# First attention set: rounded parts of q, k and v by transfers into places of later weights, x split out of PSUM, and the first halves of two batches first

**Trace summary.** How to read it: one execution, slowest core, us unless ns; L and a number is a source line. 1 busy time by engine, 2 the same in 40 slices (tenths; PEclk the granted TensorE clock), 3 DMA queues, 4 the chain that set the end, 5 groups by cost and what they waited for, 6 DMA issues and landing times.

```text
span 1031.8 us, 17526 instructions
## 1 busy us (share of the span) xinstructions
PE 996.2 (97%) x6249; PEld 914.2 (89%) x6249; DVE 572.4 (55%) x1461; ACT 477.7 (46%) x1103; POOL 558.7 (54%) x548
## 2 busy tenths in 40 slices
PE   3679999999999999999999999999999999999998
PEld 2578999999999999999999998888888888888898
DVE  6698855655665566566656356552533525243345
ACT  6756765655665665666654242431312304132222
POOL 5778866677776777776775445632414214231322
PEclk9999999999999999999999999999999999999999
DMA  5683242232332332232421244011001101100010
GB/s 175 219 304 90 61 115 70 60 113 72 86 98 70 99 96 66 78 99 62 118 73 37 72 164 186 0 41 42 1 1 41 41 0 41 41 0 0 20 42 21
DMA packets 42683, 77.74 MB, mean 75 GB/s; under 512 B 4528, under 2 KB 25072, under 8 KB 42608
## 3 DMA queue, kind: packets, MB, share of 16 engines
q1 hardware_dynamic: 41456, 72.57, 22.7%
q0 software_dynamic: 1152, 4.19, 1.3%
HBM read 62.97 MB, written 13.78 MB: 74 GB/s over the span
## 4 chain that ended last, share of the span: by engine, by line
PE 91%; DVE 5%; issue 2%; ACT 1%; DMA 1%; POOL 1%; DVEq 0%
PE ps_u L668 29%; PE ps_u L654 28%; PE ps_s L668 10%; PE ps_s L654 10%; PE ps_t L609 4%; PE ps_s L594 3%; PE ps_o L634 2%; PE ps_s L596 2%; PE ps_o L630 2%; DVE w_lo L931 1%; PE ps_o L623 1%; DVE rden L858 1%; DVE pt L864 1%; DVE g_tmp L887 0%; DMA w_raw<-w 0%
## 5 line engine op out<-in xcount | busy, mean ns | idle before, releaser
L1022 POOL TENSOR_TENSOR g_lo<-g_tmp,g_hi 128x288 fp32r<-128x288 f32 (+3 forms) x208 | 199.4, 965 | 342.6 <-ACT g_hi L772 342.1
L668 PE MATMUL ps_u<-g_hi,w_hi 128*128 128x288 f32 (+3 forms) x672 | 214.4, 319 | 0.5 <-DVE y_sum L914 0.5
L654 PE MATMUL ps_u<-x_hi,w_hi 128*128 128x288 f32 (+3 forms) x664 | 212.4, 320 | 0.1
L668 PE MATMUL ps_u<-g_lo,w_hi 128*128 128x288 f32 (+3 forms) x672 | 211.4, 315 | 0.0
L668 PE MATMUL ps_u<-g_hi,w_lo 128*128 128x288 f32 (+3 forms) x672 | 210.7, 314 | 0.0
L654 PE MATMUL ps_u<-x_lo,w_hi 128*128 128x288 f32 (+3 forms) x664 | 209.3, 315 | 0.0
L654 PE MATMUL ps_u<-x_hi,w_lo 128*128 128x288 f32 (+3 forms) x664 | 208.8, 314 | 0.0
L777 ACT ACTIVATE g_tmp<-g_tmp,half_col 128x512 f32<-128x512 f32 (+1 forms) x80 | 54.5, 682 | 283.7 <-DVE g_tmp L898 283.7
L1005 POOL TENSOR_TENSOR prob<-prob,rden 128x576 f32<-128x576 f32 (+4 forms) x160 | 126.9, 819 | 73.2 <-DVE rden L860 73.2
L668 PEld LDWEIGHTS ps_u<-g_hi,w_hi 128*128 128x128 f32 x672 | 127.2, 189 | 7.5 <-DVE y_sum L914 0.7
L668 PEld LDWEIGHTS ps_u<-g_lo,w_hi 128*128 128x128 f32 x672 | 127.4, 190 | 6.0
(11 more groups left out here) (86 smaller groups left out, 1786.1 us busy)
## 6 DMA issues: line engine op xcount, KB each, us to landing
qk_raw<-qk SPq DMA_DIRECT2D x48, 384.0 KB, 3.4
w_raw<-w SPq DMA_DIRECT2D x32, 512.0 KB, 5.5
v_raw<-v SPq DMA_DIRECT2D x32, 160.0 KB, 2.5
w_hi<-w POOLq DMA_DIRECT2D x8, 512.0 KB, 5.3
y<-y_sum SPq DMA_DIRECT2D x4, 1024.0 KB, 4.5
qk_raw<-qk SPq DMA_DIRECT2D x8, 448.0 KB, 4.0
y_scratch<-y_sum SPq DMA_DIRECT2D x6, 576.0 KB, 3.9
x_raw<-y_scratch SPq DMA_DIRECT2D x4, 768.0 KB, 4.5
```

What stands on the lines that cost most here:

```text
L654: last = nc.tensor.matmul(unit_bank(T, u), w[:, fc, P * k:P * k + P], x[:, k, 0:n], start=(k == 0 and x is xh and w is w_hi), stop=(k == K ...
L668: last = nc.tensor.matmul(unit_bank(T, u), w[:, fc, DM + P * m:DM + P * m + P], x[:, c, 0:n], start=(c == 0 and w is w_hi and x is gh), st ...
L1022: nc.gpsimd.tensor_tensor(gl[:, fc % HALF, 0:w], gt[:, fc % RING, 0:w], gh[:, fc % HALF, 0:w].bitcast(F32), ALU.subtract).then_inc(s_glo, 1)
```

**Old kernel.**

| what | value |
|---|---|
| median of 3 runs | 1033.84 us (1033.32 to 1037.76) |
| the profiled execution, own time / span | 1033.95 us / 1031.8 us |
| PE (TensorE matmul) busy | 996.2 us, 97% of the span |
| DVE / ACT / POOL busy | 572.4 / 477.7 / 558.7 us |
| granted TensorE clock, mean | 0.997 of full speed |
| moved by DMA | 77.74 MB, of it 4.19 MB by the POOL queue |

**Reference program.**

```python
# attention with a forget gate: 4 batches, 8 heads, 576 tokens, 64 columns of a head
scores = q @ k.T / 8 ; cum = cumsum(log(clip(f, 1e-4, 1)))
scores = where(causal, -1e9, scores + cum[:, None] - cum[None, :])
x = softmax(scores) @ v                              # heads joined: (2304, 512)
h = x @ w_in ; g = max(h, 0) + alpha * min(h, 0)     # feed-forward 1: 512 -> 2048 -> 512
x = g @ w_out
h = x @ w2_in ; g = where(h >= 1, h, where(h <= -1, 0, (h + 1)**2 / 4))
y = g @ w2_out                                       # feed-forward 2, same sizes
```

**Modification.**

- Set 0's q, k and v are no longer loaded head by head and rounded by ACT. Transfers of the POOL queue round them on the way, in three groups of heads for q and k and two for v, into the places in which chunks 8 to 15 of the weights lie later; plain transfers bring the raw values there for the low parts, which POOL subtracts as before. The rows of the decay sums go there straight from SBUF for all 8 heads, and the store of the sums to DRAM moves behind them.
- Chunks 8 to 15 of the weights wait for the passes of set 0 that used their places. All 16 chunks are now rounded by transfers (8 of 16 before); of the low parts of the first 4 chunks DVE makes two and POOL two, the other 12 stay with DVE. 4 chunks instead of 8 have their steps beside set 0.
- Set 0's normalisation of the probabilities moves from POOL to ACT. Its output is rounded by ACT from PSUM straight to `x_hi`, and DVE subtracts from PSUM straight to `x_lo`; `x_high` and `x_low` of block 1 are gone.
- The order of sets and blocks is now: first half of batch 0, first half of batch 1, second half of batch 0, second half of batch 1, then as before. Beside block 1 runs a set of 256-token passes (before: 320 tokens with up to 576 keys).
- The times in the tables are set anew for all sets and blocks (only the table of set 0 is shown).

```diff
+HOME = FC - H
+QK_GROUPS = [(0, 2), (2, 5), (5, H)]
+V_GROUPS = [(0, 3), (3, H)]
...
+ORDER = [(0, 0), (1, 0), (0, 1), (1, 1), (2, 0), (2, 1), (3, 0), (3, 1)]
+
+
 def shape_of(n):
 
-    return SHAPES[n >= 2 * H][n // H % 2]
+    b, part = ORDER[n // H]
+    return SHAPES[b >= 2][part]
+
...
 W_SEMS = 8
-W1_FIRST = 8
+W1_FIRST = 4
...
-    first, middle = (T - 1) // 2 * S, SPLIT_X if T <= 2 else S // 2
-    return (first, first + middle) if T % 2 == 1 else (first + middle, first + S)
+    b, part = ORDER[T - 1]
+    middle = b * S + (SPLIT_X if b < 2 else S // 2)
+    return (middle, b * S + S) if part else (b * S, middle)
 
 
 def low_by_pool(c):
 
-    return c % 2 == 1 and c >= FC
+    return c % 2 == 1 and c >= FC or c < W1_FIRST and c % 2 == 0
...
 WHEN = [
     {
-        "load_qk": [-3.654], "load_cum": [-2.811], "load_v": [-1.379], "high": [-2.198], "low": [-2.53],
-        "score": [-1.667, -1.528], "reduce": [-1.426, -1.18], "exp": [-1.047, -0.868], "v_high": [0.37],
-        "v_low": [0.136], "rden": [-0.923], "norm": [-0.637], "turn": [0.02], "evacuate": [0.359], "pt_low": [0.34],
-        "value": [0.674], "join": [0.839],
+        "low": [-2.618], "score": [-2.231, -2.181], "reduce": [-1.8, -1.65], "exp": [-1.6, -1.4], "rden": [-1.1],
+        "norm": [-0.944], "turn": [-0.7], "evacuate": [-0.066], "pt_low": [0.147], "v_low": [-0.899],
+        "value": [0.239], "fetch": [0.5], "join": [0.613],
     },
...
-    for part, (high, low) in enumerate(X_FIRST):
-        steps += [(high, ("x_high", 1, part)), (low, ("x_low", 1, part))]
     for c in range(FC):
         if c < W1_FIRST:
             time, lag = SET0_LAST - (H - (H * c + H // 2) / W1_FIRST + W1_BEFORE) * SET0_EVERY, W1_LAG * SET0_EVERY
         else:
             time, lag = W1_LATER + (c - W1_FIRST) * W1_LATER_EVERY, W1_LATER_LAG
-        steps += [(time + lag, ("w_low", c))]
-        steps += [(time, ("w_high", c))] if c < W1_FIRST else [(time - W1_HIGH_AHEAD, ("load_high", c))]
+        steps += [(time + lag, ("w_low", c)), (time - W1_HIGH_AHEAD, ("load_high", c))]
...
+        with ExitStack() as early:
+            first_raw = sb("first_raw", [P, FC, 2 * DM], scope=early)
         w_hi = sb("w_hi", [P, FC, 2 * DM], F32R)
         with ExitStack() as early:
             w_raw = sb("w_raw", [P, FC, 2 * DM], scope=early)
...
             def load_w1(c):
                 if c >= W_SEMS:
                     w_low_wait(sp, c - W_SEMS)
+                if c >= HOME:
+                    sp.wait_ge(s_pv, groups(c - HOME + 1))
                 sp.dma_start(w_raw[:, c, :], w1[c, :, :]).then_inc(s_w[c % W_SEMS], 16)
...
+            def load_qk_first(g):
+                n0, n1 = QK_GROUPS[g]
+                sp.dma_start(first_raw[0:D, HOME + n0:HOME + n1, 2 * SPLIT_X:4 * SPLIT_X],
+                             qk[n0:n1, 0:D, 0:2 * SPLIT_X].rearrange("h p s -> p h s")).then_inc(s_qk0[g], 16)
+
+            def load_v_first(g):
+                n0, n1 = V_GROUPS[g]
+                kt = SPLIT_X // P
+                sp.dma_start(w_raw[:, HOME + n0:HOME + n1, kt * D:2 * kt * D],
+                             v[n0:n1, :, 0:kt, :].rearrange("h p k d -> p h (k d)")).then_inc(s_v0[g], 16)
+
+            def rows_first(n):
+                sp.dma_start(qk_home(n)[D:D + 2, 3 * SPLIT_X:4 * SPLIT_X].bitcast(F32),
+                             cum_parts[n:n + 1, :, 0:SPLIT_X].bitcast(F32)).then_inc(s_cum0[group_of(QK_GROUPS, n)], 16)
+
             sp.dma_start(f_sb[:, :], f).then_inc(s_f, 16)
-            load_qk(0)
-            load_qk(1)
-            load_v(0)
-            sp.wait_ge(s_rows, 2)
+            load_qk_first(0)
+            load_v_first(0)
+            load_qk_first(1)
             sp.wait_ge(s_cum_lo, 1)
-            for n in range(2):
-                sp.dma_start(lo[D:D + 2, n, QW:QW + SPLIT_X].bitcast(F32),
-                             cum_parts[n:n + 1, :, 0:SPLIT_X].bitcast(F32)).then_inc(s_cum_in[n], 16)
+            for n in range(H):
+                rows_first(n)
             load_w1(0)
-            sp.wait_ge(s_cum_lo, 2)
-            sp.dma_start(cum_dram, cum_parts[:, :, :].bitcast(F32)).then_inc(s_cum_st, 16)
+            load_qk_first(2)
+            load_v_first(1)
             sp.dma_start(alpha_sb[:, :], alpha).then_inc(s_alpha, 16)
-            sp.wait_ge(s_cum_st, 16)
...
+                if what[0:2] == ("load_qk", H):
+                    sp.wait_ge(s_cum_lo, 2)
+                    sp.dma_start(cum_dram, cum_parts[:, :, :].bitcast(F32)).then_inc(s_cum_st, 16)
...
+                    if n < H:
+                        g = group_of(QK_GROUPS, n)
+                        pe.wait_ge(s_cum0[g], 16 * (QK_GROUPS[g][1] - QK_GROUPS[g][0]))
...
+                if n < H:
+                    q_at, w, t, to = BASE[i], KEYS[i], qk_home(n), ps_s[:, banks[0], 0:KEYS[i]]
+                    nc.tensor.matmul(to, t[:, 2 * SPLIT_X + q_at:2 * SPLIT_X + q_at + P], t[:, SPLIT_X:SPLIT_X + w],
+                                     start=True, stop=False)
+                    nc.tensor.matmul(to, t[0:D + 2, q_at:q_at + P], t[0:D + 2, 3 * SPLIT_X:3 * SPLIT_X + w],
+                                     start=False, stop=True).then_inc(s_score, 1)
+                    return
...
-                        for v0, part in ((0, 0), (0, 1), (D, 0)):
-                            last = nc.tensor.matmul(ps_o[0:D, n % 2, o0:o0 + w], v_st[:, n % 2, kt, v0:v0 + D],
+                        for v0, part in ((0, 0), (0, 1), (SPLIT_X // P * D, 0)):
+                            last = nc.tensor.matmul(ps_o[0:D, n % 2, o0:o0 + w], v_home(n)[:, v0 + kt * D:v0 + kt * D + D],
...
-                            pe.wait_ge(s_xlo[step[2]], 1)
+                            pe.wait_ge(s_join, 2 * X_PARTS[step[2]][1])
...
+                if kind == "norm" and n < H:
+                    act.wait_ge(s_rden, n + 1)
+                    for at, off in zip(shape.tiles, shape.off):
+                        t = prob[:, buf, off:off + KEYS[at]]
+                        last = nc.scalar.activation(t, t, ACT.Copy, scale=rden[:, buf, at:at + 1])
+                    last.then_inc(s_norm, 1)
...
+                    if n < H:
+                        rows = slice(D * (n % 2), D * (n % 2) + D)
+                        nc.scalar.activation(x_hi[rows, n % H // 2, 0:qw], ps_o[0:D, buf, 0:qw], ACT.Copy).then_inc(s_ocopy, 1)
+                        return
...
 
-                        dve.wait_ge(s_pv, groups(n + 1))
-                        nc.vector.tensor_copy(x_raw[D * (h % 2):D * (h % 2) + D, h // 2, 0:qw],
-                                              ps_o[0:D, buf, 0:qw]).then_inc(s_join, 1)
+                        dve.wait_ge(s_ocopy, n + 1)
+                        rows = slice(D * (h % 2), D * (h % 2) + D)
+                        nc.vector.tensor_tensor(x_lo[rows, h // 2, 0:qw], ps_o[0:D, buf, 0:qw],
+                                                x_hi[rows, h // 2, 0:qw].bitcast(F32), ALU.subtract).then_inc(s_join, 1)
                         return
...
-            nc.vector.memset(hi[D:2 * D, :, 0:QW].bitcast(F32), 0.0).then_inc(s_clear, 1)
-            dve.wait_ge(s_clear, 1)
-            nc.vector.memset(hi[D:D + 2, :, 0:QW].bitcast(F32), -1.0 / SCALE).then_inc(s_rows, 1)
+            nc.vector.memset(w_hi[D:D + 2, HOME:FC, 0:SPLIT_X].bitcast(F32), -1.0 / SCALE).then_inc(s_const, 1)
...
+                if what[0:2] == ("rden", 2):
+                    nc.vector.memset(hi[D:D + 2, :, 0:QW].bitcast(F32), -1.0 / SCALE).then_inc(s_rows, 1)
+                    for part in range(len(X_PARTS)):
+                        nc.vector.memset(prob[:, part, PAD:], 0.0).then_inc(s_xlo[part], 1)
...
-                    pool.wait_ge(s_qkhi, n + 1)
+                if kind == "low" and n < H:
+                    pool.wait_ge(s_qk0[group_of(QK_GROUPS, n)], 16)
+                    pool.wait_ge(s_qk0_cast[group_of(QK_GROUPS, n)], 32)
+                    t = qk_home(n)
+                    nc.gpsimd.tensor_tensor(t[0:D, 2 * SPLIT_X:4 * SPLIT_X], first_raw[0:D, HOME + n, 2 * SPLIT_X:4 * SPLIT_X],
+                                            t[0:D, 0:2 * SPLIT_X].bitcast(F32), ALU.subtract).then_inc(s_qklo, 1)
+                if kind == "low" and n >= H:
+                    pool.wait_ge(s_qkhi, n + 1 - H)
                     qw = shape.q1 - shape.q0
                     nc.gpsimd.tensor_tensor(lo[0:D, buf, QW - qw:QW + shape.kw], qk_raw[0:D, buf, 0:qw + shape.kw],
                                             hi[0:D, buf, QW - qw:QW + shape.kw].bitcast(F32), ALU.subtract).then_inc(s_qklo, 1)
-                if kind == "v_low":
-                    pool.wait_ge(s_vhi, n + 1)
+                if kind == "v_low" and n < H:
+                    pool.wait_ge(s_v0[group_of(V_GROUPS, n)], 16)
+                    pool.wait_ge(s_v0_cast[group_of(V_GROUPS, n)], 16)
+                    t, half = v_home(n), SPLIT_X // P * D
```

(140 more changed lines are left out.)

91 lines of the change are left out of this document (39 added, 52 removed).

**Forecast.** PE limits the kernel behind the first 60 us; ahead, DVE's rounds per head set the pace. Savings of 5, 3 and 1 to 2 us, with 1 to 3 us given back, were summed as about 9.5 us: 1024 us, 80% range 1015 to 1034.

**Outcome.** Change in run time: +1.7%.

The changed kernel took 1052.41 us in the median (4 runs, 1046.59 to 1052.8; before 1033.58 us in 4 runs). The ratio is 1.0166, 95% interval 1.014 to 1.0193. The profiled execution has a span of 1051.0 us, against 1031.8 us.

What follows compares the result with a forecast made beforehand.

Steps and rivals of the forecast that it cites:

- the three savings: First 60 us: shorter rounds about 5 us, dropping x_low some 3 us, an earlier first score perhaps 1 to 2 us.
- the 1 to 3 us that it gives back: Waits for weights, from 8 more chunks read twice (4 MB, 13 us of transfers) and 12 chunks still to split.
- The weight subtraction leaves most rounds: Set 0's rounds on DVE: 1.23 us removed from most, a round about 3.4 us, 8 rounds save about 5 us.
- Dropping x_low and the stall around it: Ahead of block 1's first units: x_low's 1.77 us on POOL and its stall go, saving some 3 us.
- An earlier first score: Start of set 0 on PE: scores begin sooner, worth perhaps 1 to 2 us.
- The added transfers fit partly into idle capacity: 4 MB more weight reads partly use earlier idle DMA capacity (52% busy), so only 1 to 3 us come back.
- The normalisation on ACT costs nothing: Set 0: ACT takes the normalisation and gives up its own weight and q, k, v copies for it.
- The way to the other side: Doubled weight traffic, chunks 8 to 15 held, starves block 1 by 13 us, end near 1038 us; slower: 0.11.
- PE's own work stays the same: Whole kernel: the change leaves the amount of PE's work as it was.

**Why the prediction was wrong.**

The forecast was 1024 us, a gain of 9.5 us; measured were 1052.4 us, 18.8 us slower than before, outside the range of 1015 to 1034 us. Its 9.5 us are the three savings alone (5, 3, and 1 to 2 us); the 1 to 3 us that it gives back are not taken off, and with them the sum would have been some 7.5 us.

**The main cause** is the start of the first attention set: block 1's first unit came at 68.14 us instead of 48.45 us, and behind it PE idled no more than before. The 18.8 us fall into three parts, in the order in which they were taken away; the first two are good to some 2 to 3 us (an estimate), as DVE's delays differ from one execution to another: at the same step 5.28 us in one trace, 1.81 us in another, whose kernel took 1050.0 us. The largest is POOL's queue. POOL was held for 14.16 us ahead of the issue of a rounding transfer of v, because the space for the descriptors of its transfers was full; the low parts of v for all heads, and of q and k for heads 2 to 7, stand behind it in POOL's order. With twice the space (and two small buffers moved to make room) the hold was gone and the kernel took 1045.0 us (7.5 us less); with the space as it was and that one transfer issued three heads later, 1043.4 us.

The second part is new: POOL, freed of the normalisation, had no wait for DVE left in this set and worked through it without a gap, and DVE's steps did not get to run: a step of 0.17 us took 5.28 us, and with the larger space a subtraction of 1.23 us took 6.53 us. One wait more on POOL (the low part of a head's q and k waits for DVE's reciprocal of two heads earlier), on top of the larger space, brought 1040.0 us (5.0 us less). The Trainium skill, SBUF — State Buffer, section "SBUF: two separate sides", says that DVE (in a two-port mode, or with two inputs from SBUF beside a GpSimd operation that reads SBUF) and GpSimd, here POOL, take a shared port pair of SBUF by an exclusive lock: the one that starts first has it for its whole instruction, and the other is blocked. The traces agree on the blocking (5.28 us instead of 0.17 us), and show more: DVE did not get in between POOL's steps of 0.45 to 1.3 us either; in the 5.28 us it waited through six of them and an issue. While a DVE subtraction ran at last, to 48.81 us, a POOL step of 0.45 us took 1.44 us in turn.

The rest is 1040.0 - 1033.6 = 6.4 us; block 1's first unit came at 55.08 us there, 6.6 us late. Some 5.2 us of it are late data: POOL waited 7.1 us for v, and the first value product came at 24.81 us instead of 19.66 us. Another 1.5 us lie in the rounds behind it (29.3 us from the first value product to the last, 27.8 us before). With the weights' transfers put behind the heads' data it came at 20.47 us, but then the first weight chunk was late (POOL waited 11.40 us for it), and the time was 1041.4 us. So putting the weights later is not enough; the transfers of the first 30 us delay each other. Whether their amount or their slowness counts more was not separated.

Point by point:

- The weight subtraction leaves most rounds, so that a round falls from 4.0 to about 3.4 us: right for single rounds, wrong for the sum. The value products of heads 2 to 4 came 3.2 and 3.35 us apart. But this describes a set that is running, and the loss came in its first three heads: the eight value products, for which 5 us less were forecast, span 33.0 us instead of 27.8 us, and 29.3 us in the best run.
- Dropping x_low and the stall around it saves some 3 us: wrong. From head 6's value product to block 1's first unit it was 4.2 us, against 4.3 us before.
- An earlier first score, worth 1 to 2 us: wrong. It came at 15.06 us, 6.9 us later, waiting for decay rows among large transfers; a queue of their own did not help (15.38 us). By itself this cost under 1 us: with the weights' transfers later, the first score came at 14.72 us and the first value product still at 20.47 us, 0.8 us later than before the change.
- The added transfers fit partly into idle capacity of DMA engines that were 52% busy, and give back only 1 to 3 us: this is the step that failed. The old busy share was taken as room, POOL's queue as free, and only the weights' 4 MB were counted. The set's own q, k and v, now loaded twice (2,560 KB by POOL's queue and 1,536 KB plain, where 2,560 KB were loaded before), stood in no term. In the first 20 us the DMA engines' share went from 0.52 to 1.14 (the packet times of both queues are added, so it can exceed 1) while the bytes went only from 172 to 206 GB/s. Packets of 2,048 bytes in SyncE's queue took 158 ns in the median of the first 32 us (208 ns in POOL's), against 84 ns in the first 40 us before. And nothing was charged for a queue whose issue can wait: the low parts of the set's q, k and v are all made by the engine that issues these transfers. In place of 1 to 3 us, the hold at the issue alone cost 7.5 us and the late data some 5 us.
- The normalisation on ACT costs nothing, as ACT gives up other work for it: true of ACT (busy for 24.9 us up to block 1's first unit, 35.2 us before), but it removed a dependence that gives DVE its turns. With the normalisation back on POOL, and the larger space, the kernel took 1041.6 us, 3.3 us less than without.
- The way to the other side, doubled weight traffic that starves block 1, with the end near 1038 us: not what happened. From the first unit to 160 us PE idled 7.1 us, against 8.5 us before, though the DMA engines were 97% busy from 80 to 100 us; 5.2 of the 7.1 us were waits for DVE, none for a weight.
- PE's own work stays the same: right, 997.1 against 996.2 us.

**What to carry to other kernels.**

An engine that issues its own rounding transfers can be held by them: idle time marked "issue" ahead of a transfer, ending when an earlier transfer of the same queue lands, is a sign that the queue's space is full, as it was here. Give it more space (1045.0 instead of 1052.4 us here), or issue large transfers behind the work that others wait for (1043.4 us). When an operation moves to another engine, look also at the waits that go with it: they may have been what let two engines take turns.

**What the runs showed of the hardware that was not expected.**

- The space for descriptors limits how far POOL's transfers run ahead: with 1024 bytes of a partition the seventh transfer (192 to 512 KB each) waited 2.42 us at its issue and the ninth 14.16 us; with 2048 bytes neither was held. The Trainium skill, DMA: Bandwidth & Descriptors, section "SWDGE vs HWDGE vs iDMA", says that descriptors are appended to rings in SBUF; that the issuing engine stands when they are full is shown by these runs.
- A small transfer on a queue of its own does not pass a crowd: 2 KB rows issued at 6.1 us by ACT's queue let PE start at 15.38 us, by SyncE's at 15.06 us.
- A blocked DVE instruction appears as a long one, not as idle time: 5.28 us on 128x2 elements, 0.17 us elsewhere. Busy shares hide it; a group's mean against its shortest shows it. Steps that read PSUM were not held beside POOL's subtractions (0.29 and 0.42 us as elsewhere), and how long a step was held differed between executions (5.28 and 1.81 us at the same place).
